# A 128x24 copy between two stages of scans, moved from VectorE to ScalarE

### What is the reference?

```python
def _attn_ref(r, k, v, w, u) -> np.ndarray:
    B, H, S, D = r.shape                       # 2, 8, 768, 48
    state = np.zeros((B, H, D, D), dtype=np.float32)
    y = np.zeros_like(r)
    for t in range(S):
        kt, vt, rt, wt = (k[:, :, t], v[:, :, t], r[:, :, t], w[:, :, t])
        cur = np.einsum('bhd,bhe->bhde', u[None] * kt, vt)
        y[:, :, t] = np.einsum('bhd,bhde->bhe', rt, state + cur)
        state = wt[:, :, :, None] * state + np.einsum('bhd,bhe->bhde', kt, vt)
    return y.astype(np.float32)
```

### What does the change do?

The copy of the block totals into `tot` is issued by ACT with an activation (Copy) in place of DVE's `tensor_scalar`. In ACT's list it stands ahead of everything for the first pair, and for each later pair ahead of the state diagonal of the pair before. It waits for both suffix scans of its pair, and from the second pair on for POOL's `r_tile` and DVE's `k_blk` of the pair before. DVE's reciprocal, which reads the same totals and does not need the copy, keeps its place, and DVE waits for the copy ahead of the two short scans.

```diff
+        s_tots = sem("s_tots")
...
+            def totals(j):
+                act.wait_ge(s_suf, 2 * (j + 1))
+                if j >= 1:
+                    act.wait_ge(s_rtile, j)
+                    act.wait_ge(s_kblk, j)
+                act.activation(tile_tots[:, :, 1:BT1], pre[:, :, BLK].rearrange("p (n m) -> p n m", m=BT), ACT.Copy).then_inc(s_tots, 1)
+
+            totals(0)
             current(0)
             for j in range(PAIRS):
                 divided(j, 0)
...
                 divided(j, 1)
+                if j + 1 < PAIRS:
+                    totals(j + 1)
                 diagonal(j)
...
                 totals = pre[:, :, BLK].rearrange("p (n m) -> p n m", m=BT)
-                link(dve.tensor_scalar(tile_tots[:, :, 1:BT1], totals, 1.0, None, ALU.mult))
                 if j >= 1:
                     dve.wait_ge(s_kdiv, 2 * j)
                 link(dve.reciprocal(tot_inv[:, :, :], totals))
                 after_last()
+                dve.wait_ge(s_tots, j + 1)
                 link(dve.tensor_tensor_scan(flat(coef_k[:, :, :])[:, ::-1], tot[:, NT * BT1:0:-1], tile_link,
```

### Where does the old version spend its time?

How to read it: one execution, slowest core, us unless ns; L and a number is a source line. 1 busy time by engine, 2 the same in 40 slices (tenths; PEclk the granted TensorE clock), 3 DMA queues, 4 the chain that set the end, 5 groups by cost and what they waited for, 6 DMA issues and landing times. The chain is left out here.

```text
span 1144.0 us, 18280 instructions
## 1 busy us (share of the span) xinstructions
PE 1121.9 (98%) x6888; PEld 1009.7 (88%) x6888; DVE 485.1 (42%) x919; ACT 440.5 (39%) x922; POOL 232.1 (20%) x239
## 2 busy tenths in 40 slices
PE   8999999999999999999999999999999998999997
PEld 7888888999989989999998999999999887999996
DVE  6896352221222221222222122222212465999995
ACT  5785223122122212212221221222123475988884
POOL 5675221022012102201210220121022220111001
PEclk9999999999999999999999999999999999999999
DMA  8421604000500410050031005003000316999991
GB/s 304 145 91 58 229 1 171 24 1 1 194 1 1 153 43 1 1 194 1 1 133 63 1 1 194 1 1 110 2 1 1 138 50 228 369 380 376 358 332 58
DMA packets 61558, 126.07 MB, mean 110 GB/s; under 512 B 3097, under 2 KB 45886, under 8 KB 61488
## 3 DMA queue, kind: packets, MB, share of 16 engines
q1 hardware_dynamic: 59504, 120.30, 29.8%
q0 software_dynamic: 1984, 4.75, 1.1%
HBM read 101.03 MB, written 25.39 MB: 111 GB/s over the span
## 5 line engine op out<-in xcount | busy, mean ns | idle before, releaser
L930 DVE SCALAR_TENSOR_TENSOR h_lo<-hid,h_hi 128x512 fp32r<-128x512 f32 x168 | 116.1, 691 | 496.5 <-ACT h_hi L765 496.2
L765 ACT ACTIVATE h_hi<-hid 128x512 fp32r<-128x512 f32 x168 | 100.5, 598 | 543.4 <-PE hid L1110 543.4
L708 POOL TENSOR_TENSOR w_lo<-raw,w_hi 128x384 fp32r<-128x384 f32 x128 | 129.7, 1014 | 655.9 <-ACT w_hi L748 655.9
L1123 PE MATMUL acc<-w_hi,h_hi 128*128 128x384 f32 x736 | 250.0, 340 | 0.8 <-DVE x_tok L968 0.8
L1123 PE MATMUL acc<-w_hi,h_lo 128*128 128x384 f32 x736 | 249.2, 339 | 0.0
L1123 PE MATMUL acc<-w_lo,h_hi 128*128 128x384 f32 x736 | 248.6, 338 | 0.0
L1110 PE MATMUL hid<-x_hi,w_hi 128*128 128x512 f32 x576 | 227.5, 395 | 0.9 <-DVE x_lo L882 0.5
L1110 PE MATMUL hid<-x_hi,w_lo 128*128 128x512 f32 x576 | 227.0, 394 | 0.0
L1110 PE MATMUL hid<-x_lo,w_hi 128*128 128x512 f32 x576 | 226.6, 393 | 0.0
L1123 PEld LDWEIGHTS acc<-w_hi,h_hi 128*128 128x128 f32 x736 | 138.1, 188 | 9.1 <-issue 1.5
L1123 PEld LDWEIGHTS acc<-w_lo,h_hi 128*128 128x128 f32 x736 | 138.1, 188 | 8.4
(11 more groups left out here) (265 smaller groups left out, 1323.9 us busy)
## 6 DMA issues: line engine op xcount, KB each, us to landing
raw<-in_moe_w SPq DMA_DIRECT2D x54, 1536.0 KB, 9.0
rows<-filler SPq DMA_DIRECT2D x8, 2328.0 KB, 17.4
m_x<-rows SPq DMA_DIRECT2D x19, 194.0 KB, 4.9
w_pad<-in_w SPq DMA_DIRECT2D x8, 396.5 KB, 3.7
k_ch<-in_k SPq DMA_DIRECT2D x8, 384.0 KB, 3.4
r_ch<-in_r SPq DMA_DIRECT2D x8, 384.0 KB, 4.5
v_sb<-in_v SPq DMA_DIRECT2D x8, 288.0 KB, 4.9
out_y<-m_y,m_token POOLq DMA_INDIRECT x19, 6.8
```

Source lines behind the costliest of these rows:

```text
L708: pool.tensor_tensor(lo[q][m][:, a:b], raw[m][:, a:b], hi[q][m][:, a:b].bitcast(F32), ALU.subtract).then_inc(s_wlo, 1)
L765: act.activation(h_hi[st % HB][:, :], hid[st % HB][:, :], ACT.Relu).then_inc(s_hhi, 1)
L930: dve.scalar_tensor_tensor(h_lo[st % HB][:, :], hid[st % HB][:, :], 0.0, h_hi[st % HB][:, :].bitcast(F32), ALU.max, ALU.subtract).then_inc ...
L1123: mm = pe.matmul(acc[j][:, 0:DM], a[st % HB][:, j * P:(j + 1) * P], b[q][1][:, f * DM:(f + 1) * DM], start=(f == 0 and x == 0), stop=(f == ...
```

### How fast was the old version?

| | before |
|---|---|
| median of 3 runs | 1144.65 us (1144.47 to 1145.11) |
| the profiled execution, its own time | 1145.73 us |
| its span in the trace | 1144.0 us |
| PE busy | 1121.9 us (98%) |
| DVE busy | 485.1 us (42%) |
| ACT busy | 440.5 us (39%) |
| POOL busy | 232.1 us (20%) |
| TensorE clock granted, mean | 0.999 of full speed |

### What did the forecast say?

The prediction took a two-period loop through nearly full TensorE and VectorE to set the attention stage's pace. First pair 0.30 plus seven periods at 0.15 gave 1.35 us saved, so 1143.3 us, range 1142.0 to 1144.5.

### Did it help?

The edit hardly moved the run time (-0.21%).

| | before | after |
|---|---|---|
| median of 16 runs each, taken side by side | 1144.97 us | 1142.47 us (1142.10 to 1143.07) |
| ratio to before, 95% interval | | 0.9979 (0.9973 to 0.9986) |
| span of the profiled execution | 1144.0 us | 1140.8 us |

The change takes 2.4 to 2.5 us off, 0.21%. The two profiled executions lie 3.2 us apart. The one of before took 1145.73 us, 0.76 us above its median, and the one of after 0.11 us above its own, so about 0.7 us of that distance belongs to these two executions and not to the change. The kernel before, timed beside the experiments, had a median of 1145.26 us next to experiments 1 to 4 and 1144.98 us next to 5 and 6; ratios are to be compared rather than times.

The account below looks back on a forecast made before the run.

Parts of the forecast that it names:

- the gain reaches the end: Behind the attention stage TensorE is 98% busy, so the saving was expected to reach the end nearly whole.
- the other side: ScalarE's copy overruns its idle gap by 0.2 us, delaying short scans: 1.6 us lost, 1146.3 us; slower by over 0.2%: 0.04.
- the tail of the mask product before it: Part of VectorE's 0.52 us copy, expected to delay the reciprocal instead; saving taken as 0.30 of at most 0.44 us.
- a loop of two periods, through yps and TensorE: Attention stage: yps, x_tok through keys, k_tile, transposes, TensorE to a later pair's yps; 0.30 us saved gives 0.15 a period.
- the 0.30 us forecast for the first pair: The first head pair was to give the full VectorE saving, 0.30 us, not half of it.
- the upper size of the forecast (2.0 us): Total gain if VectorE saves 0.44 us a pair, worth 0.22 us a period: 2.0 us.
- faster by over 0.2%: Whole-kernel outcome under 1142.4 us, given chance 0.14; within 0.2% had 0.82.

Follow-up runs that it names:

- experiments 1 to 4: Kernel before with second VectorE copy 0.9997, with w_lo behind kr_half 0.9994; changed kernel with unread SBUF copy back 1.0003, with w_lo behind kr_half 0.9976.
- 5 and 6: Changed kernel with unread VectorE copy back, written to PSUM: 1143.40 us, 0.9985; kernel before with two cur_v buffers: 1143.47 us, 0.9987.

### Why was the prediction right in direction and too small in size?

**The main cause.** VectorE's copy of the block totals was held beside a GpSimd instruction, and the time of the hold was booked as its own. It needs 0.17 us alone, but it did not end before GpSimd's cur_v product had ended: 0.52 us in six of the eight pairs, its end 0.04 us behind GpSimd's, and 1.27 us in the first pair, beside GpSimd's rk product. Moving it away pulled the reciprocal forward by 0.44 us a pair. About 0.09 us of that are the copy's own slot (what a second such copy, put right behind it, added), and 0.35 us are the hold. Three runs show it from both sides. With ScalarE's copy in use, a VectorE copy that nobody reads, in the old place, brought the kernel back to the time of before when it wrote to SBUF (ratio 1.0003, period 10.94 us) and left 1.6 to 1.7 us of the gain when it wrote to PSUM (0.9985, 10.61 us). With the copy untouched and only cur_v started earlier, by a second cur_v buffer, the copy took 0.17 us and the time fell by 1.5 us (0.9987, 10.60 us).

The page "SBUF — State Buffer" of the Trainium skill, section "Who interferes with whom", says that VectorE and GpSimd share one pair of SBUF ports as an exclusive lock, which a VectorE instruction needs in its two-port mode, or with two SBUF inputs while GpSimd reads SBUF: whichever instruction issues first keeps it to its end, and the other is blocked. The traces agree in both orders, for two instructions that read two SBUF tensors each: VectorE's product of the receivers with `pre` (the r product, 0.95 us alone) took 1.80 us behind GpSimd's w_lo, and w_lo (1.00 us alone) took 1.74 us behind an r product that began 0.07 us earlier. The page "VectorE: DVE Perf Modes", section "What auto-detection actually checks", says that a one-source instruction takes the two-port mode only with source and destination both in SBUF; the copy to PSUM at 0.19 us against 0.51 agrees.

**Right: ScalarE takes the copy for nothing, and the gain reaches the end.** The copy fits into the idle time ahead of the state diagonal, takes 0.24 us where 0.2 was estimated, and ends 1.8 us early. From the second pair to the seventh the diagonal starts 0.66 to 0.67 us behind the state scan's start with and without it; only in the first pair did VectorE wait for the copy, 0.19 us. The loss of 1.6 us named as the other side did not appear. The traces are 3.20 us apart at the last transposes and 3.2 us at the end of the program, so TensorE, nearly full behind the stage, passed the lead on whole.

**Wrong: the size of what VectorE saves.** The prediction took 0.30 us of at most 0.44, holding part of the copy's 0.52 us for the tail of the mask product before it, which the reciprocal would inherit. The reciprocal inherited nothing: from x_tok to the reciprocal it is 1.27 us in place of 1.71, the full 0.44. The row of the copy, 171 ns at its shortest and 516 in the median for the same 24 elements, was the sign, and it stood in the rows of before: two thirds of the median were not the copy's own work but a wait.

**Wrong: the loop.** The prediction let the pace be set by a loop of two periods, through yps and TensorE, and so counted half of the saving per pair, 0.15 us; it did not add that loop up from rows. In the last periods a loop of one period was the tighter one, through GpSimd: x_tok to the reciprocal 1.71, to the end of the k product (keys times `suf`) 1.74 (86.87 to 88.61), to the end of w_lo 2.53 (k_tile, then w_lo), to the end of the r product 0.81 (held for w_lo), and 4.16 of long scans and the state scan to the next x_tok, 10.95 us in all against a period of 10.94. The same sum after is 1.27 + 1.75 + 2.52 + 0.82 + 4.16 = 10.52 against 10.51. A sum from one x_tok to the next comes to the period in any case; what speaks for the loop is that no wait for TensorE lies on it and that the other four terms stayed within 0.01 us, so that the 0.44 us came off in full: the last three periods lost 0.43 us each. A second VectorE copy, too, added its whole 0.09 us to the last periods.

The loop holds only while w_lo starts first, and in before it did so by 0.01 us (90.14 to 90.15). In that order VectorE's 0.23 us wait for yps cost nothing, since the r product behind it was held for w_lo anyway. In the kernel with a second VectorE copy behind the first, the r product once started 0.07 us ahead of w_lo, and the period behind that was 10.20 us. What an earlier yps would be worth is therefore not shown.

**The sum.** 0.30 + 7 x 0.15 = 1.35 us was forecast, and about 2.5 us measured (3.20 between the two traces). The last three periods gave 0.43 us each in place of 0.15. The three before them gave 1.58 together: after, they were 10.49, 10.49 and 10.43 us with no recorded wait ahead of the transposes, so TensorE's own pace stood in place of 11.21 (0.47 of it a stop that nothing explains), 10.84 and 10.94 us. The first pair gave less than its copy was long. Its reciprocal came 1.11 us earlier and its transposes 0.87, but at the second pair's transposes only 0.33 us were left: TensorE had to wait 0.72 us for ScalarE's k_rows, and ScalarE's list had started only 0.32 us earlier (its activation cur at 12.28 in place of 12.60). That this comes near the 0.30 us forecast for the first pair is chance.

1142.47 us lies in the range of 1142.0 to 1144.5, near its lower end. It is inside because the range was wide: both errors, the saving on VectorE taken as 0.30 in place of 0.44 us and the half of it per period, point the same way, and even the upper size of the forecast (2.0 us) stayed below the 2.5 measured. The result lies on the border of "faster by over 0.2%", which had a chance of 0.14: the time is just above 1142.4 us, the ratio just beyond 0.2% (0.21%, interval 0.14 to 0.27).

**What stays open.** In the kernel before, w_lo alone moved to where VectorE runs its long scans, which takes the hold of the r product away, did not move the time (0.9994, 0.9985 to 1.0003). The periods were 10.86 and 10.57 us in turns, which looks like the two-period loop of the prediction; but the copy was held longer there as well (0.77 and 0.90 us). The two were not separated. With the same move in the kernel after, the period was 10.40 us and the time that of the kernel after (1142.54 us). Why the first periods of before were slower than TensorE's pace was not tested.

### What carries over to other kernels?

When one small VectorE instruction shows very different durations for the same shape, look at what GpSimd runs at its end before looking at its own engine. Here the wait between the two engines was booked as busy time, and it went when the instruction moved to ScalarE, when its target was PSUM, and when the GpSimd neighbour ran earlier. Moving a neighbour later can lengthen it: with w_lo moved back, cur_v started later and the copy grew from 0.52 to 0.90 us. Count such holds as links when closing a loop around the engines: with them the loop here had one period, without them two. And before believing in a loop, add up its rows and see that no link has time to spare.

### What did the runs show of the hardware that was not expected?

- A VectorE copy of 24 elements per partition from SBUF to SBUF took 0.17 us alone and 0.52, 0.77, 0.90, 1.27 and 1.43 us beside GpSimd products of two SBUF tensors. Where both ends were read off (cur_v at 86.91 and 53.51, rk at 10.65), it ended 0.04 to 0.05 us behind the GpSimd instruction.
- The r product, two SBUF inputs and 0.95 us alone, ended 0.80 to 0.82 us behind w_lo's end in every pair of the kernels before and after in which it was held. In the kernel after it took 0.98, 1.10, 1.22, 1.33 and 1.37 us for this reason, the longer the earlier it started within w_lo.
- VectorE's reciprocal, also SBUF to SBUF and 24 elements per partition, was not held: 0.29 us in the middle of cur_v (83.66, with cur_v from 82.99 to 84.14), and 0.29 us elsewhere. The scans, with one input in PSUM, kept 1.82 us for two beside rk.
- The hold goes both ways and by a margin of hundredths of a microsecond: w_lo took 1.74 us in place of 1.00 when the r product began 0.07 us ahead of it.
